# Reordered loads, a fused exponential and chained quadrant differences in an attention and two-layer MLP kernel

## The chip, the cores and the metric

One core of a Trainium2 chip runs the whole program in a single launch. The metric is the device time of that launch in microseconds, from runs of the whole kernel; a profile of one more execution shows where the time lies.

## What is computed

Chunked attention with eight memory keys per head, and behind it two gated MLP layers without a residual. Cut to what matters:

```python
# q, k, v: (4, 8, 768, 64); mem_k, mem_v: (4, 8, 8, 64)
for c in range(24):                       # chunks of 32 queries, window 16 left, 8 right
    scores = 0.125 * q_c @ concat(mem_k, k_ctx).T
    scores = scores - max(scores, axis=-1, keepdims=True)
    a = exp(scores)
    a = a / (sum(a, axis=-1, keepdims=True) + 1e-9)
    out_c = a @ concat(mem_v, v_ctx)
x = out.transpose(0, 2, 1, 3).reshape(3072, 512)
h = x @ w_in;  x = (h * clip(h + 3, 0, 6) / 6) @ w_out        # 512 -> 2048 -> 512
h = x @ w_in2; x = max(0.01 * h, h) @ w_out2
```

## The kernel before

**Arithmetic.** The four matrix products of the MLP are done by a Strassen-Winograd scheme of seven products over 2x2 quadrants, and each fp32 product is made of three matmuls: an operand is split into a rounded high part (`w_hi`, `o_hi`, a cast on ScalarE) and the remainder (`w_lo`, `o_lo`, a subtraction on VectorE). A product of the up layers (L647) is 6 matmuls of 384 columns, a unit of the down layers (L714) 12. The first eight weight chunks of the first layer are used for "plain" units (L602, 12 matmuls, no Strassen), which need only the four raw weight blocks of their chunk, not the sums.

**Order.** Every engine runs a list written out by hand, and semaphores tie the lists together. Four stretches follow one another: the opening, then `up(0)`, `down(0)`, `up(1)`, `down(1)`. Sequences 1 to 3 of the attention are interleaved into `up(0)`; the opening does sequence 0, in twelve groups of 64 queries.

**The opening.** For group n TensorE does `turn(n)` (transposes the probabilities, L568), then a plain unit or four warm-up matmuls on zeroed data (`warm`, L586), `scores(n + 3)` (L556), `mix(n)` (probabilities times values, L579), and another plain unit. Plain unit 0 follows `mix(6)`, units 1 and 2 lie in group 7, and so on to units 9 and 10 in group 11 (`ALONE_UNITS`); units 2c and 2c + 1 use weight chunk c. VectorE does `normalise(n)`, the gates of the plain units, `centre(n + 2)` (row maximum and subtraction) and `low_F` of a weight chunk. ScalarE does `turned(n)` (copies the transposed probabilities), `exponentiate(n + 2)`, `evict_x(n)`, the activations of the plain units (`bend_plain`) and `high_F` of a chunk. `FIRST_HIGH` and `FIRST_LOW` say behind which group each chunk is cast and subtracted. All loads of the opening are issued by SyncE in one list: `load_qk` (queries and keys), `load_v`, `load_raw` (a weight chunk, two buffers: chunk c waits until `low_F(c - 2)` is done, `wF_ready`) and `store_plain`; a wait in that list holds everything behind it.

**Down layers.** Units run over (batch b, operation op, u), op in the order 2, 1, 3, 6, 7, 5, 4 with u = 0 to 3. `high_d` and `low_d` split each operand, 7 units ahead. VectorE also makes the quadrant differences in place, `make_td(kind)`: T0 = D - B, T1 = B - A, T2 = A + T0, T3 = C - T2. Kinds 0, 1 and 2 are made behind the `low_d` of op 3, kind 3 behind op 7. `g_block` and `G_PLACE` say in which of four places a quadrant lies.

**The turn of the layers.** Behind the last units of `down(0)` ScalarE and VectorE split the seven operands of the next layer (`high_u`, `low_u`), and the first weight chunks of that layer (`high_01`, `high_2`, `high_S`, `low_...`). GpSimd makes the four sums of a chunk in `w_sum`, which is one buffer: it starts the next chunk when `low_S` has read the last. ScalarE also issues `load_raw(2, c)`, which waits for buffers in its own list.

Of the kernel before, what the change touches and what calls it, by code (L numbers as in the profile page):

```python
# [30 lines left out]
ROLE = {1: A_, 2: C_, 3: D_, 4: C_, 5: B_, 6: A_, 7: D_}  # L31
T_OF = {7: 0, 5: 1, 6: 2, 4: 3}
# [88 lines left out]
def attention_mlp_mlp(nc, dims, qk_t, v_w, w_laid, x2_dram, g_dram, out):  # L121
# [10 lines left out]
    with ExitStack() as ctx:  # L132
# [36 lines left out]
        row_sum = sb("row_sum", [P, PAIRS], AT + 27168)  # L169
# [23 lines left out]
        max_ready = sem("max_ready")  # L193
        centred = sem("centred")
# [78 lines left out]
        def t_count_d(m, b, kind, u):  # L273
            return T_BASE["D", m] + 16 * b + (12 + u if kind == 3 else 3 * u + kind) + 1
# [42 lines left out]

        def g_block(b, role, u):
            return G[:, G_PLACE[(role + b) % 4], 2 * u:2 * u + 2, :]
# [73 lines left out]
        def _(sp):  # L393
# [19 lines left out]
            def load_g(m, b, role, u):  # L413
                sp.dma_start(g_block(b, role, u), g_dram[m, b, role, 2 * u:2 * u + 2].rearrange(
                    "c p t -> p c t")).then_inc(g_loaded[(role + b) % 4][u], 16)
# [19 lines left out]
            def up(m):  # L435
                for s in range(U_SLOTS):
# [111 lines left out]
        def _(pe):  # L548
            def scores(n):
                pe.wait_ge(qk_loaded[group_slot(n)], 16 * group_round(n))  # L550
                if n >= 2:
                    pe.wait_ge(centred, n - 1 if n < GPS else n)
# [173 lines left out]
            for n in range(GPS):  # L726
# [4 lines left out]
                else:  # L731
                    warm(4)
# [13 lines left out]
        def _(act):  # L746
            def exponentiate(n):
                act.wait_ge(centred, n + 1)
# [76 lines left out]
            def high_d(m, n):  # L825
# [7 lines left out]
                else:  # L833
                    act.wait_ge(g_loaded[(ROLE[op] + b) % 4][u], 16 * (NB * m + b + 1))
                nc.scalar.copy(o_hi[:, n % RING], g_block(b, ROLE[op], u)).then_inc(o_hi_ready, 1)  # L835

# [38 lines left out]
            def up(m):  # L875
                for s in range(U_SLOTS):
# [12 lines left out]
                    if m == 0:  # L889
# [44 lines left out]
            def down(m):  # L934
# [3 lines left out]
                for n in range(RING, ND + RING):  # L938
# [11 lines left out]
                    elif m == 0:  # L950
# [16 lines left out]
            exponentiate(0)  # L967
            exponentiate(1)
            for n in range(GPS):
# [6 lines left out]
                if n + 2 < GPS:  # L976
                    exponentiate(n + 2)
# [12 lines left out]
        def _(dve):  # L990
            per_key = [P, PAIRS, KEYS]

            def centre(n):
                s = ps[:, score_bank(n), 0:PAIRS * KEYS].rearrange("p (a b) -> p a b", a=PAIRS)
                dve.wait_ge(scored, n + 1)
                if n >= 2:
                    dve.wait_ge(centred, n - 1)
                nc.vector.reduce_max(row_max[:, n % 2], s, AX_X).then_inc(max_ready, 1)
                dve.wait_ge(max_ready, n + 1)
                nc.vector.tensor_tensor(probs_of(n), s, row_max[:, n % 2].unsqueeze(2).to_broadcast(per_key),  # L1000
                                        ALU.subtract).then_inc(centred, 1)

            def normalise(n):
                s = probs_of(n)
                dve.wait_ge(exped, n + 1)
                nc.vector.reduce_sum(row_sum[:], s, AX_X).then_inc(sum_ready, 1)
                dve.wait_ge(sum_ready, n + 1)
                nc.vector.tensor_scalar_add(row_sum[:], row_sum[:], EPS).then_inc(sum_eps, 1)
# [306 lines left out]
```

## Time and profile before

| | us |
|---|---|
| median of 3 runs | 1080.63 (1076.28 to 1080.84) |
| the profiled execution, its own time | 1080.31 |
| its span, first to last instruction | 1078.5 |
| TensorE busy in the span | 1058.6 |
| VectorE busy | 836.5 |
| ScalarE busy | 526.0 |
| GpSimd busy | 113.9 |

The span leaves out 1.8 us ahead of the first instruction and behind the last. TensorE's busy time counts matmuls that overlap and the warm-up matmuls too, so what it leaves idle is a lower bound on what could be saved.

### The profile page before, as it was taken

Reading aid. Unit: us, or ns where it says so; the run is one execution under the profiler, and the core shown is the slowest. Engines: PE = TensorE matmul, PEld = TensorE weight load, DVE = VectorE, ACT = ScalarE, POOL = GpSimd, SP = SyncE. Lnnn points to the kernel's source line nnn. Section 1 sums busy time; section 2 is a strip of 40 time slices with the busy share of each in tenths; the row PEclk is TensorE's granted clock in tenths of the full one; section 3 lists DMA queues with packets and bytes.
Section 4 is the critical chain, followed back from the end, with each engine's and each line's share of the span. In section 5 each row is a group of like instructions: output and inputs, shape, how many; then the busy total and the mean of one; then the engine's idle time right before and its main releaser. Section 6 shows DMA issues by size and latency. Waiting matters only on the chain.

```text
span 1078.5 us, 18846 instructions
## 1 busy us (share of the span) xinstructions
PE 1058.6 (98%) x7196; PEld 1029.8 (95%) x7196; DVE 836.5 (78%) x1269; ACT 526.0 (49%) x863; POOL 113.9 (11%) x134
## 2 busy tenths in 40 slices
PE   8899999999999989999999899999999999999998
PEld 6798999999999989999999899999999999999998
DVE  6667899797698995958587799485798987768593
ACT  3454566565576744444444455242455544444441
POOL 0001312000024400000000341000124100000000
PEclk9899999999999999999999999999999999999999
DMA  8667656445358645261612453424468352525301
GB/s 207 190 194 208 198 167 196 151 141 172 98 181 278 203 140 198 84 208 40 198 73 74 174 178 126 160 103 161 149 213 276 128 191 89 205 88 194 100 30 44
DMA packets 91785, 167.41 MB, mean 155 GB/s; under 512 B 8656, under 2 KB 74192, under 8 KB 91184
## 3 DMA queue, kind: packets, MB, share of 16 engines
q1 hardware_dynamic: 87088, 149.42, 42.5%
q10 hardware_dynamic: 4608, 16.78, 4.8%
q8 instruction: 58, 0.95, 0.4%
q14 instruction: 31, 0.25, 0.1%
HBM read 103.25 MB, written 62.91 MB: 154 GB/s over the span
## 4 chain that ended last, share of the span: by engine, by line
PE 88%; DVE 6%; DMA 3%; issue 1%; ACT 1%; POOL 0%; SPq 0%; ACTq 0%; DVEq 0%; POOLq 0%
PE ps L714 40%; PE ps L647 35%; PE ps L602 6%; PE ps L556 3%; PE ps L579 2%; PE ps L568 2%; DMA w_raw<-in_w_up 1%; DMA first_qk<-in_qk_t 1%; DVE o L1073 1%; DVE g L1111 1%; DMA w_raw<-in_w_down 1%; DVE s L1104 1%; DVE o L1067 0%; DVE w_lo L1042 0%; DVE d L1176 0%
## 5 line engine op out<-in xcount | busy, mean ns | idle before, releaser
L714 PE MATMUL ps<-o,w_hi 128*128 128x384 f32 x1792 | 454.9, 334 | 4.0 <-issue 2.3
L647 PE MATMUL ps<-o,w_hi 128*128 128x384 f32 x1568 | 403.0, 338 | 3.3 <-ACT s L841 2.9
L714 PEld LDWEIGHTS ps<-o,w_hi 128*128 128x128 f32 x1792 | 323.2, 188 | 5.5 <-issue 2.9
L714 PE MATMUL ps<-o,w_lo 128*128 128x384 f32 x896 | 299.3, 334 | 0.0
L835 ACT CAST o<-G 128x768 fp32r<-128x768 f32 x224 | 186.2, 837 | 217.5 <-PE ps L714 174.1
L647 PEld LDWEIGHTS ps<-o,w_hi 128*128 128x128 f32 x1568 | 282.1, 188 | 8.1 <-issue 4.6
L1073 DVE TENSOR_TENSOR o<-G,o 128x768 fp32r<-128x768 f32 x224 | 213.7, 969 | 98.0 <-ACT o L835 97.9
L647 PE MATMUL ps<-o,w_lo 128*128 128x384 f32 x784 | 263.0, 335 | 0.0
L714 PEld LDWEIGHTS ps<-o,w_lo 128*128 128x128 f32 x896 | 168.2, 188 | 0.0
L647 PEld LDWEIGHTS ps<-o,w_lo 128*128 128x128 f32 x784 | 147.7, 188 | 0.0
L1104 DVE TENSOR_TENSOR s<-s,ps 128x384 f32<-128x384 f32 x168 | 90.7, 550 | 58.1 <-PE ps L647 57.5
L538 POOL TENSOR_TENSOR w_sum<-w_raw 128x256 f32<-128x256 f32 x32 | 27.5, 860 | 725.1 <-DVE w_lo L1042 375.4
L602 PE MATMUL ps<-o,w_hi 128*128 128x384 f32 x256 | 68.8, 350 | 0.0
L849 ACT COPY s<-ps 128x384 f32<-128x384 f32 x56 | 26.8, 478 | 59.9 <-PE ps L647 59.9
L870 ACT ACTIVATE g<-s,half 128x384 f32<-128x384 f32 x72 | 43.7, 616 | 22.7 <-DVE s L1104 22.6
L1122 DVE SCALAR_TENSOR_TENSOR g<-s 128x384 f32<-128x384 f32 x96 | 53.2, 586 | 0.0
L755 ACT COPY probs_T<-ps 96x512 f32<-96x512 f32 x48 | 27.9, 582 | 49.8 <-PE ps L579 38.0
L602 PEld LDWEIGHTS ps<-o,w_hi 128*128 128x128 f32 x256 | 45.5, 191 | 2.0
L800 ACT CAST w_hi<-w_sum 128x1024 fp32r<-128x1024 f32 x32 | 33.5, 1046 | 25.7 <-PE ps L647 12.9
L602 PE MATMUL ps<-o,w_lo 128*128 128x384 f32 x128 | 43.6, 341 | 0.0
L1111 DVE SCALAR_TENSOR_TENSOR g<-g,s 128x384 f32<-128x384 f32 x72 | 39.8, 569 | 2.0 <-ACT g L870 2.0
L1176 DVE TENSOR_TENSOR d<-d,ps 128x768 f32<-128x768 f32 x34 | 31.6, 948 | 11.2 <-PE ps L714 5.7
(70 smaller groups left out, 1032.3 us busy)
## 6 DMA issues: line engine op xcount, KB each, us to landing
g_dram<-g SPq DMA_DIRECT2D x256, 192.0 KB, 2.1
G<-g_dram SPq DMA_DIRECT2D x128, 384.0 KB, 4.6
qk<-in_qk_t SPq DMA_DIRECT2D x42, 330.0 KB
w_raw<-in_w_up ACTq DMA_DIRECT2D x16, 512.0 KB, 4.3
w_raw<-in_w_down ACTq DMA_DIRECT2D x16, 512.0 KB, 5.1
v_win<-in_v_w SPq DMA_DIRECT2D x42, 192.0 KB, 4.2
x<-d SPq DMA_DIRECT2D x16, 384.0 KB, 2.3
x<-x SPq DMA_DIRECT2D x4, 1536.0 KB, 6.8
```

The costliest lines, as they stand in the source:

```text
L556: last = nc.tensor.matmul(ps[hh * QT:(hh + 1) * QT, score_bank(n), p * KEYS:(p + 1) * KEYS], src[:, h * QT:(h + 1) * QT], src[:, H * QT + ...
L602: last = nc.tensor.matmul(ps[:, plain_bank(k), 0:TH], wt, ot, start=(kh == 0 and kt == 0 and i == 0), stop=(kh == 1 and kt == 1 and i == 2 ...
L647: last = nc.tensor.matmul(ps[:, u_bank(J, op), 0:TH], wt, ot, start=(n == 0 and op in (1, 2, 5)), stop=(n == 5), skip_group_check=True)
L714: last = nc.tensor.matmul(ps[:, banks.start + e, 0:TH], wt, ot, start=(fresh and c == 0 and i == 0), stop=(c == CH - 1 and i == 2), skip_g ...
L800: nc.scalar.copy(w_hi[:, c, 3:7, :], w_sum[:]).then_inc(wS_hi, 1)
L835: nc.scalar.copy(o_hi[:, n % RING], g_block(b, ROLE[op], u)).then_inc(o_hi_ready, 1)
L870: nc.scalar.activation(g[:, n % 4, :], U_H[blk](J), ACT.Relu, bias=half[:], scale=1.0 / 6.0).then_inc(bent, 1)
L1073: nc.vector.tensor_tensor(o_lo[:, n % RING], g_block(b, ROLE[op], u), o_hi[:, n % RING].bitcast(F32), ALU.subtract).then_inc(o_ready, 1)
L1104: nc.vector.tensor_tensor(s, s, ps[:, bank, 0:TH], ALU.add).then_inc(summed[blk], 1)
L1111: nc.vector.scalar_tensor_tensor(out=tile, in0=tile, scalar=1.0, in1=h, op0=ALU.min, op1=ALU.mult).then_inc(gated, 1)
L1122: nc.vector.scalar_tensor_tensor(out=tile, in0=h, scalar=0.01, in1=h, op0=ALU.mult, op1=ALU.max).then_inc(gated, 1)
L1176: nc.vector.tensor_tensor(tile[0][:], tile[1][:], d_block(bank), ALU.add).then_inc(done, 1)
```

## The change

Both ends of the program's hand-written order are changed, and no product of the MLP is added or removed.

In the opening, SyncE's list puts the window loads of groups 2 to 8 ahead of the weight chunks, and weight chunks 0 to 2 ahead of the last window loads; chunk c is cast and subtracted behind a later group, and chunk 7 in the first slots of `up(0)`. The subtraction of the row maximum moves into the exponential: VectorE makes minus the scaled maximum (`bias_ready`), and ScalarE reads the scores from PSUM in four pieces, one for each pair of heads, with that bias and with the row sum as a second output (`first_exponentiate`). A group's scores bank is then free when its four exponentials are done, and VectorE's row sum goes. `warm(4)` becomes `warm(3)`.

In the down layers T1 is made from T2 (D - T2 = B - A) behind op 6, and T0 is written over B instead of D, so op 5 reads D's block and op 7 reads B's; the places of the quadrants are exchanged accordingly. At the turn, `load_raw(2, 3)` moves from ScalarE's last steps of `down(0)` to slot 7 of `up(1)`, and `low_S(2, 0)` stands one step sooner and ahead of `low_2`.

```diff
+D_ROLE = {1: A_, 2: C_, 3: D_, 4: C_, 5: D_, 6: A_, 7: B_}
...
+        def g_place(b, role):
+            return G_PLACE[(role if b % 2 == 0 else 3 - role)]
...
@@ SyncE, up(0) and the opening
                         store_plain(10)
+                        load_v(GPS + 2)
...
             load_qk(0)
             load_qk(1)
-            load_qk(2)
-            load_v(0)
-            for n in range(3, 9):
+            for n in range(2, 9):
                 load_qk(n)
-                load_v(n - 2)
-                if n in (4, 6):
-                    load_raw(sp, -1, n // 2 - 2)
+                if n < 8:
+                    load_v(n - 2)
+            load_raw(sp, -1, 0)
+            load_v(6)
+            load_qk(9)
+            load_raw(sp, -1, 1)
             load_v(7)
+            load_qk(10)
+            load_raw(sp, -1, 2)
             load_v(8)
+            load_qk(11)
             for n in range(9, GPS):
-                load_qk(n)
                 load_v(n)
-            load_raw(sp, -1, 2)
+            store_plain(0)
+            load_qk(GPS)
             load_raw(sp, -1, 3)
-            load_qk(GPS)
-            store_plain(0)
-            load_qk(GPS + 1)
-            load_raw(sp, -1, 4)
             for n in range(8, GPS):
                 store_plain(2 * n - 15)
                 store_plain(2 * n - 14)
-                if n == 8:
-                    load_qk(GPS + 2)
-                else:
-                    load_v(GPS + n - 9)
-                if n < GPS - 1:
-                    load_raw(sp, -1, n - 3)
+                if n < 10:
+                    load_qk(GPS + n - 7)
+                else:
+                    load_v(GPS + n - 10)
+                load_raw(sp, -1, n - 4)
@@ TensorE, scores and the opening
-                if n >= 2:
-                    pe.wait_ge(centred, n - 1 if n < GPS else n)
+                if n > GPS:
+                    pe.wait_ge(centred, n - GPS)
+                elif n >= 2:
+                    pe.wait_ge(first_exped, PAIRS * (n - 1))
...
-                    warm(4)
+                    warm(3)
@@ ScalarE
+            def first_exponentiate(n):
+                act.wait_ge(bias_ready, n + 1)
+                for p in range(PAIRS):
+                    nc.scalar.activation(probs_of(n)[:, p, :], ps[:, score_bank(n), p * KEYS:(p + 1) * KEYS], ACT.Exp,
+                                         bias=row_max[:, n % 2, p:p + 1], scale=SCALE,
+                                         accum_out=row_sum[:, n % 2, p:p + 1]).then_inc(first_exped, 1)
...
-                nc.scalar.copy(o_hi[:, n % RING], g_block(b, ROLE[op], u)).then_inc(o_hi_ready, 1)
+                nc.scalar.copy(o_hi[:, n % RING], g_block(b, D_ROLE[op], u)).then_inc(o_hi_ready, 1)
...
+                        if s == 3:
+                            high_F(7)
...
+                    if m == 1 and s == 7:
+                        load_raw(act, 2, 3)
...
                             load_raw(act, 2, 2)
-                            load_raw(act, 2, 3)
-
-            FIRST_HIGH = {3: 0, 4: 1, 6: 2, 7: 3, 8: 4, 9: 5, 10: 6, 11: 7}
+
+            FIRST_HIGH = {6: 1, 7: 2, 8: 3, 9: 4, 10: 5, 11: 6}
...
-                    exponentiate(n + 2)
+                    first_exponentiate(n + 2)
+                if n == 5:
+                    high_F(0)
                 evict_x(n)
@@ VectorE, centre and normalise
+                if n < GPS:
+                    nc.vector.tensor_scalar_mul(row_max[:, n % 2], row_max[:, n % 2], -SCALE).then_inc(bias_ready, 1)
+                    return
...
-                dve.wait_ge(exped, n + 1)
-                nc.vector.reduce_sum(row_sum[:], s, AX_X).then_inc(sum_ready, 1)
-                dve.wait_ge(sum_ready, n + 1)
+                if n < GPS:
+                    dve.wait_ge(first_exped, PAIRS * (n + 1))
+                else:
+                    dve.wait_ge(exped, n - GPS + 1)
+                    nc.vector.reduce_sum(row_sum[:, n % 2], s, AX_X).then_inc(sum_ready, 1)
+                    dve.wait_ge(sum_ready, n - GPS + 1)
...
@@ VectorE, make_td and its place
-                    nc.vector.tensor_tensor(d, d, bb, ALU.subtract).then_inc(t_made, 1)
-                elif kind == 1:
-                    nc.vector.tensor_tensor(bb, bb, a, ALU.subtract).then_inc(t_made, 1)
+                    nc.vector.tensor_tensor(bb, d, bb, ALU.subtract).then_inc(t_made, 1)
                 elif kind == 2:
                     dve.wait_ge(t_made, t_count_d(m, b, 0, u))
-                    nc.vector.tensor_tensor(a, a, d, ALU.add).then_inc(t_made, 1)
+                    nc.vector.tensor_tensor(a, a, bb, ALU.add).then_inc(t_made, 1)
+                elif kind == 1:
+                    dve.wait_ge(t_made, t_count_d(m, b, 2, u))
+                    nc.vector.tensor_tensor(d, d, a, ALU.subtract).then_inc(t_made, 1)
...
                             make_td(m, b, 0, u)
+                            make_td(m, b, 2, u)
+                        elif op == 6:
                             make_td(m, b, 1, u)
-                            make_td(m, b, 2, u)
...
+                            low_F(6)
+                        if s == 4:
                             low_F(7)
...
                         if i == 3:
+                            low_S(2, 0)
                             low_2(2, 0)
                             low_2(2, 1)
-                        if i == 4:
-                            low_S(2, 0)
-
-            FIRST_LOW = {4: 0, 5: 1, 7: 2, 8: 3, 9: 4, 10: 5, 11: 6}
+
+            FIRST_LOW = {5: 0, 7: 1, 8: 2, 9: 3, 10: 4, 11: 5}
```

## Rows read from the trace of the kernel before

**Rows 1.** Timeline of the opening: start us, us, engine, line, op [idle before, releaser]

```profile
13.56 0.88 PE L556 MATMUL ps<-first_qk 66*64 66x96 f32 x16
...
16.34 0.88 PE L556 MATMUL ps<-first_qk 66*64 66x96 f32 x16
...
26.38 0.88 PE L556 MATMUL ps<-first_qk 66*64 66x96 f32 x16 [1.28 <-DMA first_qk<-in_qk_t]
...
33.58 0.88 PE L556 MATMUL ps<-qk 66*64 66x96 f32 x16
...
43.41 0.69 PE L579 MATMUL ps<-probs_T,first_v 96*64 96x64 f32 x16 [2.71 <-ACT probs_T L755]
```

**Rows 2.** Chain that ended last, in the opening: start us, us, what

```profile
21.39 0.92 PE ps L586 x4
...
26.25 15.57 DMA w_raw<-in_w_up
...
44.10 3.46 PE ps L602 x12
...
68.13 6.44 PE ps L602 x36
```

**Rows 3.** Stretches: us, busy of PE, PEld, DVE, ACT, POOL, PEclk, DMA share, GB/s

```profile
20.00:30.00 10.00, 8.70 (x114) 7.05 (x109) 8.09 (x16) 5.82 (x11) 0.00 (x0) 0.89 0.81 209
...
28.00:30.00 2.00, 2.00 (x8) 1.60 (x6) 1.60 (x3) 1.99 (x4) 0.00 (x0) 0.50 0.98 252
```

**Rows 4.** Waits of TensorE, 300 to 420 us, then 820 to 1079 us: total, times, longest

```profile
PE ps L714 <- DVE o L1073: 1.7, 2, 1.1
PE ps L714 <- issue: 1.2, 1, 1.2
...
PE ps L714 <- issue: 1.1, 1, 1.1
```

**Rows 5.** Timeline at the turn of the layers; then two stretches, columns as in Rows 3

```profile
601.85 4.18 ACTq L386 DMA_DIRECT2D w_raw<-in_w_up  x2
...
606.70 0.59 PE L647 MATMUL ps<-o,w_hi 128*128 128x384 f32 x2 [2.88 <-ACT s L841]
...
607.00:609.00 2.00, 2.00 (x11) 2.00 (x10) 1.68 (x2) 1.61 (x3) 0.00 (x0) 0.76 0.59 229
609.00:611.00 2.00, 2.00 (x8) 2.00 (x7) 2.00 (x4) 1.00 (x2) 0.11 (x1) 0.50 0.49 197
```

**Rows 6.** Chain that ended last, start of down(0)

```profile
380.22 0.87 DVE G L1083
```

**Rows 7.** DMA issues, 0 to 75 us: KB each, median us to landing

```profile
w_raw<-in_w_up SPq DMA_DIRECT2D x8, 512.0 KB, 9.2
...
first_qk<-in_qk_t SPq DMA_DIRECT2D x6, 330.0 KB
...
first_v<-in_v_w SPq DMA_DIRECT2D x6, 192.0 KB, 19.6
```

**Rows 8.** Groups by shape, 0 to 75 us: busy us, mean ns, idle before

```profile
L769 ACT CAST w_hi<-w_raw 128x1024 fp32r<-128x1024 f32 x8 | 8.4, 1048 | 6.5 <-DMA w_raw<-in_w_up 6.5
L780 ACT ACTIVATE g<-ps,half 128x384 f32<-128x384 f32 x13 | 7.6, 582 | 2.0 <-PE ps L602 2.0
L755 ACT COPY probs_T<-ps 96x512 f32<-96x512 f32 x12 | 7.0, 582 | 7.5 <-PE ps L568 7.5
...
L764 ACT COPY x<-ps 128x256 f32<-128x256 f32 x12 | 4.5, 372 | 15.8 <-PE ps L579 15.8
...
L966 ACT ACTIVATE first_act<-half 128x1 f32<-128x1 f32 x1 | 0.2, 203 | 0.0
```

**Rows 9.** Timeline of the first slots of up(0)

```profile
71.53 1.22 DVE L1019 TENSOR_TENSOR w_lo<-w_raw,w_hi 128x1024 fp32r<-128x1024 f32 x1
...
74.61 0.58 ACT L780 ACTIVATE g<-ps,half 128x384 f32<-128x384 f32 x1 [0.78 <-PE ps L602]
...
77.61 0.88 PE L556 MATMUL ps<-qk 66*64 66x96 f32 x16
```

More of the change, by code:

```diff
@@ L168, in attention_mlp_mlp @@
         row_max = sb("row_max", [P, 2, PAIRS], AT + 27136)
-        row_sum = sb("row_sum", [P, PAIRS], AT + 27168)
+        row_sum = sb("row_sum", [P, 2, PAIRS], AT + 27168)
         row_inv = sb("row_inv", [P, 2, PAIRS], AT + 27200)
@@ L193, in attention_mlp_mlp @@
         max_ready = sem("max_ready")
+        bias_ready = sem("bias_ready")
+        first_exped = sem("first_exped")
         centred = sem("centred")
@@ L273, in t_count_d @@
         def t_count_d(m, b, kind, u):
-            return T_BASE["D", m] + 16 * b + (12 + u if kind == 3 else 3 * u + kind) + 1
+            return T_BASE["D", m] + 16 * b + {0: 2 * u, 2: 2 * u + 1, 1: 8 + u, 3: 12 + u}[kind] + 1
         def bent_count(m, J, blk):
@@ L316, in attention_mlp_mlp @@
         G_PLACE = (1, 3, 0, 2)
+        def g_place(b, role):
+            return G_PLACE[(role if b % 2 == 0 else 3 - role)]
         def g_block(b, role, u):
-            return G[:, G_PLACE[(role + b) % 4], 2 * u:2 * u + 2, :]
+            return G[:, g_place(b, role), 2 * u:2 * u + 2, :]
         def y_block(blk):
@@ L414, in load_g @@
                 sp.dma_start(g_block(b, role, u), g_dram[m, b, role, 2 * u:2 * u + 2].rearrange(
-                    "c p t -> p c t")).then_inc(g_loaded[(role + b) % 4][u], 16)
+                    "c p t -> p c t")).then_inc(g_loaded[g_place(b, role)][u], 16)
             def g_in_dram(m, b):
@@ L746, in _ @@
         def _(act):
+            def first_exponentiate(n):
[4 more added lines that the diff above has]
+                                         accum_out=row_sum[:, n % 2, p:p + 1]).then_inc(first_exped, 1)
             def exponentiate(n):
-                act.wait_ge(centred, n + 1)
+                act.wait_ge(centred, n - GPS + 1)
                 nc.scalar.activation(probs_of(n), probs_of(n), ACT.Exp, scale=SCALE).then_inc(exped, 1)
@@ L833, in high_d @@
                 else:
-                    act.wait_ge(g_loaded[(ROLE[op] + b) % 4][u], 16 * (NB * m + b + 1))
-                nc.scalar.copy(o_hi[:, n % RING], g_block(b, ROLE[op], u)).then_inc(o_hi_ready, 1)
+                    act.wait_ge(g_loaded[g_place(b, D_ROLE[op])][u], 16 * (NB * m + b + 1))
+                nc.scalar.copy(o_hi[:, n % RING], g_block(b, D_ROLE[op], u)).then_inc(o_hi_ready, 1)
             def snap1(m, J):
@@ L961, in down @@
                             load_raw(act, 2, 2)
-                            load_raw(act, 2, 3)
-            FIRST_HIGH = {3: 0, 4: 1, 6: 2, 7: 3, 8: 4, 9: 5, 10: 6, 11: 7}
+            FIRST_HIGH = {6: 1, 7: 2, 8: 3, 9: 4, 10: 5, 11: 6}
             act.wait_ge(half_set, 1)
             nc.scalar.activation(first_act[:], half[:], ACT.Exp)
-            exponentiate(0)
-            exponentiate(1)
+            first_exponentiate(0)
+            first_exponentiate(1)
             for n in range(GPS):
@@ L995, in centre @@
                 dve.wait_ge(scored, n + 1)
-                if n >= 2:
-                    dve.wait_ge(centred, n - 1)
+                if n >= GPS + 2:
+                    dve.wait_ge(centred, n - GPS - 1)
+                elif n >= 2:
+                    dve.wait_ge(first_exped, PAIRS * (n - 1))
                 nc.vector.reduce_max(row_max[:, n % 2], s, AX_X).then_inc(max_ready, 1)
                 dve.wait_ge(max_ready, n + 1)
+                if n < GPS:
+                    nc.vector.tensor_scalar_mul(row_max[:, n % 2], row_max[:, n % 2], -SCALE).then_inc(bias_ready, 1)
+                    return
                 nc.vector.tensor_tensor(probs_of(n), s, row_max[:, n % 2].unsqueeze(2).to_broadcast(per_key),
@@ L1004, in normalise @@
                 s = probs_of(n)
-                dve.wait_ge(exped, n + 1)
-                nc.vector.reduce_sum(row_sum[:], s, AX_X).then_inc(sum_ready, 1)
-                dve.wait_ge(sum_ready, n + 1)
-                nc.vector.tensor_scalar_add(row_sum[:], row_sum[:], EPS).then_inc(sum_eps, 1)
+                if n < GPS:
[4 more added lines that the diff above has]
+                    dve.wait_ge(sum_ready, n - GPS + 1)
+                nc.vector.tensor_scalar_add(row_sum[:, n % 2], row_sum[:, n % 2], EPS).then_inc(sum_eps, 1)
                 dve.wait_ge(sum_eps, n + 1)
@@ L1011, in normalise @@
                     dve.wait_ge(probs_ready, n - 1)
-                nc.vector.reciprocal(row_inv[:, n % 2], row_sum[:]).then_inc(inv_ready, 1)
+                nc.vector.reciprocal(row_inv[:, n % 2], row_sum[:, n % 2]).then_inc(inv_ready, 1)
                 dve.wait_ge(inv_ready, n + 1)
@@ L1072, in low_d @@
                 dve.wait_ge(o_hi_ready, o_count_d(m, n))
-                nc.vector.tensor_tensor(o_lo[:, n % RING], g_block(b, ROLE[op], u), o_hi[:, n % RING].bitcast(F32),
+                nc.vector.tensor_tensor(o_lo[:, n % RING], g_block(b, D_ROLE[op], u), o_hi[:, n % RING].bitcast(F32),
                                         ALU.subtract).then_inc(o_ready, 1)
```

2 lines of the change are left out of this document (1 added, 1 removed).

## The prediction

> **What bounds the kernel now.** I read the page's busy times first, then TensorE's waits stretch by stretch, then the chain of waits and the timeline where TensorE was idle or slow. TensorE is busy 1058.6 of 1078.5 us, so nothing elsewhere matters unless TensorE waits for it, or does work that could go. Such places are few. In the opening it waits 1.28 us for a query and key window ahead of `scores(7)` and 2.71 us ahead of `mix(7)` [rows 1]; the second wait is ScalarE's, stuck in `high_F(2)` until weight chunk 2 lands, 15.57 us after its issue [rows 2]. After each wait the granted clock falls to its lower level (0.50 in 28 to 30 us) [rows 3], and a plain unit of 12 matmuls takes 3.46 us instead of 6.44 / 3 = 2.15 [rows 2]. At the start of `down(0)` TensorE waits 1.7 + 1.2 us for operands that VectorE makes, at the start of `down(1)` 1.1 [rows 4]. At the turn of the layers it waits 2.88 us for `snap1`, which stands on ScalarE behind the issue of two weight loads that lasts 4.18 us, and the clock falls again to 0.76 and 0.50 [rows 5]. Nearly everything else runs back to back: what the change moves there is hidden by TensorE.
>
> **The change part by part.** The sum is made against the profiled execution, 1080.31 us, 0.3 us under the median of 1080.63, so it serves for both.
>
> *Quadrant differences.* Before, VectorE makes `low_d` and three differences for each unit of op 3: four steps of 0.87 us [rows 6], 3.5 us, where TensorE needs about 2.1 us for a unit. After, it makes `low_d` and two, 2.6 us; the third comes behind op 6, whose units then cost VectorE 1.74 us, under 2.1. The four units shed 3.5 us of VectorE's lead time, more than the 1.7 + 1.2 us and the 1.1 us that TensorE lost [rows 4]. Over the four units VectorE is still late by 0.5 us a unit at most, which the lead of the first (one unit, 2.1 us) covers. What is late next is unit 15, behind a sum of `d`: I find it some 0.2 us early. The exchanged places are refilled in the same order, at the same steps, so no load moves. Gain 2.9 + 1.1 = **4.0**; bounds 2.5 and 4.0.
>
> *Turn of the layers.* With `load_raw(2, 3)` gone from ScalarE's list, `snap1` follows `load_raw(2, 2)`, whose buffer has long been read, and is done before TensorE ends its last unit. The 2.88 us go, and with them the low clock: 2 x (0.24 + 0.50) = 1.5 us in the four microseconds behind the wait [rows 5]. The other inputs of that product are ready: `low_S(2, 0)` stands sooner, so the sums of the next chunk start sooner by about one `low_u` and two small `low_2`. Late next is the moved load itself: issued in slot 7, about 606 us, as late as it was before. Behind its wait for GpSimd's sums are queued a few snapshots that TensorE needs 3 us later. Gain **4.4**; bounds 2.4 (the sums hold up slots 4 to 7) and 4.5.
>
> *Opening, groups 3 to 9.* A group took 16.34 - 13.56 = 2.78 us [rows 1]; the four warm-up matmuls of it take 0.92 [rows 2], so with three it is 2.55, and `scores(9)` could start at 13.56 + 6 x 2.55 = 28.9 us instead of 33.58 [rows 1]. Its window must have landed: group 7's landed at about 26.3 behind 8 windows of keys, 5 of values and 2 chunks, 8 x 0.338 + 5 x 0.197 + 2 x 0.524 = 4.74 MB; in the new order group 9's has 10, 7 and 1 up to itself, 5.28 MB. At 209 GB/s [rows 3, 7] that is 2.6 us later, 29.0. I take 29.0: **4.6** sooner.
>
> ScalarE must keep up. Instead of one exponential of 384 columns it does four of 96 with a bias and a sum, which the trace doesn't show. One costs between 0.203 (one column) and 0.582 (384 columns with a bias from a tile) [rows 8]; by columns it is nearer to the first, 0.30, so 1.2 us for four, bounds 0.8 and 2.3. With 0.58 and 0.37 for the two copies [rows 8] a group costs ScalarE 2.15 us, under 2.55: hidden. At the upper end it is 3.28 us, which is a rival below. VectorE sheds a subtraction and a row sum for one tiny product, off the path. The Trainium skill (ScalarE: Activation LUTs, section "What ACT_TABLE_LOAD costs") speaks against cutting an activation up: each one with a bias from a pointer costs about 280 ns before its columns. By it four cost 1.2 us, an estimate from that page; the 0.582 us row agrees with it (0.60).
>
> *Opening, groups 6 to 11.* From `scores(9)` at 33.58 to the end of plain unit 10, at 68.13 + 2.15 = 70.3, TensorE took 36.7 us [rows 1, 2]. Of these 2.71 were the wait and 3.46 - 2.15 = 1.3 the low clock behind it. So 32.7 us remain, and the unit would end at 61.7. Counted back from there, seven units of 2.15 and three times some 1.1 for `turn` and `mix` between them, unit 4, the first of chunk 2, is due at 43.3. Chunk 2 now has 11 windows of keys, 8 of values and 3 chunks up to itself, 6.86 MB, 2.12 more than the 4.74 above: landed at 26.3 + 10.1 = 36.4, in time by 6.9 us. The old wait goes. But chunk 3 is next on the list: by it 13 windows of keys, 12 of values, 4 chunks and a store have to land, 9.05 MB against the 7.99 MB by which chunk 2 landed at 41.8; 1.06 MB at 252 to 209 GB/s [rows 3] are 4.2 to 5.1 us, so 46.0 to 46.9. Behind it, in ScalarE's and VectorE's order, stand its cast (1.05), `turned(9)` (0.58), an activation (0.58) [rows 8], a gate and `low_F(3)` (1.22 [rows 9]), 4.0 us, so plain unit 6 starts at 50.0 to 50.9, where TensorE comes to it at 43.3 + 2 x 2.15 + 1.1 = 48.7: a new wait of 1.3 to 2.2. I take 2.0, since 252 GB/s is a short peak; bounds 0 and 4. Chunks 4 and 5 I find in time by one or two us. The opening ends at 63.7: sooner by 70.3 - 63.7 = **6.6**.
>
> *First slots of up(0).* Chunk 6 is now subtracted in slot 0, which ends at 71.53 + 1.22 = 72.75 on the old clock [rows 9], but plain unit 12 needs it at 68.13 + 2 x 2.15 = 72.4 [rows 2]: about 0.4 lost. `high_F(7)` stands behind the activation at 74.61 (0.58 us) [rows 9] and `low_F(7)` ahead of `centre(12)`: 75.2 + 0.4 + 1.05 + 1.2 + a gate and `centre` of 1.6 = 79.5 at least, and `scores(13)`, which needs `centre(12)`, came at 77.61 [rows 9], 78.0 with the shift: 1.5 lost. Together **-2.0**; bounds -3.5 (the clock falls) and 0. The store queue and `load_v(14)`, moved behind two stores, have some 20 us to spare.
>
> Sum: 4.0 + 4.4 + 6.6 - 2.0 = 13.0; 1080.3 - 13.0 = 1067.3, say **1067**.
>
> **The rivals.** *The wait for weights only moves.* Chunk 3 lands later than reckoned (a chunk took 9.2 us in the median, at worst 15.57 [rows 2, 7]), plain unit 6 waits 4 us, the clock falls behind that wait and behind the one in slot 5, 1.3 us each as before: 2.0 + 1.3 + 1.3 more, 1072. For it: the transfers are at 0.81 to 0.98 of their engines all the while [rows 3], and the bytes are the same. Against it: chunk 3 is asked for 8 us sooner than in the old order.
>
> *ScalarE bounds the attention groups.* With 0.58 for each of four exponentials a group takes it 2.33 + 0.95 = 3.28 us; `scores(9)` comes at 13.56 + 6 x 3.28 = 33.2, the 4.6 us shrink to 0.4: 1071. The Trainium skill says of VectorE that an accumulator output makes two instructions (VectorE: DVE Perf Modes, section "Two Vector instructions with no wait between them"); if ScalarE's does too, the price is nearer this end, and no row here shows it.
>
> *Nothing new waits.* Chunk 3 in time and `centre(12)` hidden: 4 us less, 1063.
>
> *Slower.* One mechanism: the two-buffer ring of weight chunks in SyncE's list. A buffer's round is landing + cast and subtraction with what stands between, some 3.3 us; two buffers give a chunk each (landing + 3.3) / 2. A group of two plain units takes about 5.4. At 9.2 us landing it is 6.3, nearly hidden. At 15.57 it is 9.4: 4 us late for each of chunks 2 to 5, and 1.3 of low clock each, 21 us, 1088. It decides against the old kernel's time plus half a per cent from about 14 us of landing on. Against it: the long landing was that of a chunk behind six windows, and the new order has two or three transfers ahead of one.
>
> *The moved weight loads of the turn hold ScalarE after all* is inside the bounds of that part.
>
> **How the numbers follow.** Forecast 1067 (from 1064.5 to 1070): 0.58. The wait moves, 1072: 0.20. ScalarE bounds, 1071: 0.06. Nothing new waits, 1063: 0.10. Slower, 1088: 0.03; the rest, 0.03, lies about 1077. The range runs from 1062 to 1074 and leaves out the last two, the upper part of the second and the lower part of the fourth. A measurement here tells about 0.5% (5.4 us) from no change: faster by more, under 1075.2, 0.92; within, 0.05; slower, 0.03.
>
> **What would show it.** Opening: `scores(9)` at 28 to 30 us, no wait ahead of `mix(7)`, the unit behind `mix(9)` waiting for chunk 3 at about 48 us, plain unit 10 done at 62 to 65. Slots 2 to 5 of `up(0)`: TensorE waits ahead of `scores(13)` for `centre(12)`. Start of both down layers: no wait of TensorE at units 10 to 12. Turn: `snap1` done before the last unit, clock 1.00 throughout. I am wrong if four exponentials take over 1.6 us, if chunk 3 lands after 49 us of the new time, or if slot 7's load holds the snapshots.

## The result, and the profile after

The changed kernel took **1071.4 us** in the median of 14 runs (1069.5 to 1076.4), the kernel before 1078.8 in its 14 (1075.1 to 1080.8): a ratio of 0.9937, with a 95% interval of 0.9925 to 0.9948, some 7 us less. The forecast was 1067, its range 1062 to 1074. The profiled execution took 1072.2, its span 1070.4.

The page of the changed kernel: its span, the busy time of the engines, and the chain that ended last, by engine.

```profile
span 1070.4 us, 18904 instructions
...
PE 1055.5 (99%) x7189; PEld 1028.1 (96%) x7189; DVE 828.2 (77%) x1257; ACT 536.5 (50%) x947; POOL 116.5 (11%) x134
...
PE 92%; DVE 2%; DMA 2%; issue 1%; ACT 1%; SPq 1%; POOL 0%; DVEq 0%; POOLq 0%
```

The waits of TensorE in the changed kernel (us in total, times, longest; the 1.7 of L594 is at the start and is there in the kernel before too):

```profile
PE ps L576 <- DVE probs L1042: 4.9, 2, 4.5
PE ps L594 <- DVE w_lo L1263: 1.7, 1, 1.7
PE ps L564 <- DVE probs L1025: 1.7, 2, 1.4
PE ps L655 <- DVE s L1133: 0.8, 3, 0.5
PE ps L564 <- DMA first_qk<-in_qk_t: 0.6, 1, 0.6
PE ps L722 <- issue: 0.4, 1, 0.4
PE ps L610 <- DVE w_lo L1047: 0.3, 1, 0.3
```

The waits of [rows 4] are down to the 0.4 of L722. At the turn, `snap1` (L856) is copied right behind the weight load that stays ahead of it, the first product of `up(1)` (L655) follows the last unit (L722) without a gap, and the clock stays up (the stretches below), where [rows 5] show 2.88 us of waiting and 0.50. Timeline of ScalarE's queue, ScalarE and TensorE:

```profile
599.00 0.33 ACTq L392 DMA_DIRECT2D w_raw<-in_w_up  x1
599.66 0.47 ACT L856 COPY s<-ps 128x384 f32<-128x384 f32 x1
...
600.62 0.34 PE L722 MATMUL ps<-o,w_lo 128*128 128x384 f32 x1
600.80 0.51 PE L655 MATMUL ps<-o,w_hi 128*128 128x384 f32 x2
```

The stretches around and behind that first product, at 600.80 (columns as in rows 3; [rows 5] show the ones behind 606.70, where it came before):

```profile
600.00:602.00 2.00, 2.00 (x13) 2.00 (x12) 1.25 (x2) 0.97 (x2) 1.92 (x3) 1.00 0.88 254
602.00:604.00 2.00, 2.00 (x12) 1.76 (x11) 2.00 (x2) 1.44 (x3) 0.53 (x1) 1.00 0.01 2
604.00:606.00 2.00, 1.96 (x12) 1.91 (x12) 2.00 (x4) 0.88 (x2) 0.05 (x1) 1.00 0.86 220
```

The two waits of [rows 1] are gone as well, but the opening has a longer one, 4.46 us ahead of `turn(6)`. Timeline of TensorE, `scores(8)` to `scores(9)`:

```profile
25.00 0.88 PE L564 MATMUL ps<-first_qk 66*64 66x96 f32 x16
25.71 0.64 PE L587 MATMUL ps<-probs_T,first_v 96*64 96x64 f32 x16
30.81 1.09 PE L576 MATMUL ps<-ident,probs 128*96 128x128 f32 x4 [4.46 <-DVE probs L1042]
31.55 1.63 PE L594 MATMUL ps<-w_lo 128*128 128x512 f32 x3
33.11 1.55 PE L564 MATMUL ps<-qk 66*64 66x96 f32 x16
```

`scores(8)` comes 5.5 us sooner than before (25.00, where it was at 30.46; 1.8 of this is there at `scores(3)`, 11.80 against 13.56), `scores(9)` only 0.5 (33.11, where [rows 1] has 33.58). What TensorE waited for is seen on VectorE (timeline):

```profile
23.94 0.17 DVE L1023 TENSOR_SCALAR row_max<-row_max 128x4 f32<-128x4 f32 x1
28.65 1.22 DVE L1047 TENSOR_TENSOR w_lo<-w_raw,w_hi 128x1024 fp32r<-128x1024 f32 x1 [4.54 <-ACT w_hi L784]
29.79 0.16 DVE L1036 TENSOR_SCALAR row_sum<-row_sum 128x4 f32<-128x4 f32 x1
...
30.20 0.56 DVE L1042 TENSOR_TENSOR probs<-probs,row_inv 128x384 f32<-128x384 f32 x1
```

Ahead of that stand ScalarE's cast and the landing of weight chunk 0, in the chain that ended last:

```profile
6.98 20.57 DMA w_raw<-in_w_up
27.57 1.05 ACT w_hi L784
...
35.51 3.77 PE ps L610 x12
```

VectorE idles 4.54 us in front of `low_F(0)` (L1047), which needs `high_F(0)` (L784), which needs the chunk, landed at 27.57. Only behind it in VectorE's order does `normalise(6)` come (L1036 to L1042), for which `turn(6)` waits; its exponentials had been done since 23.7. In the kernel before `low_F(0)` stood in the same way ahead of `normalise(5)`, but waited only 0.67 us there: its chunk was loaded behind five windows of keys, and now behind nine. During the wait the granted clock falls, it stays low behind it, and plain unit 0 takes 3.77 us (last line) where the prediction has 2.15. Stretches of the changed kernel:

```profile
28.00:30.00 2.00, 0.00 (x0) 0.00 (x0) 1.32 (x3) 1.72 (x3) 0.00 (x0) 0.62 0.73 227
30.00:32.00 2.00, 1.19 (x5) 1.17 (x6) 1.93 (x5) 0.06 (x1) 0.00 (x0) 0.50 0.82 202
...
36.00:38.00 2.00, 2.00 (x8) 2.00 (x7) 0.00 (x0) 0.88 (x1) 0.00 (x0) 0.50 0.72 171
38.00:40.00 2.00, 2.00 (x13) 1.95 (x12) 0.00 (x0) 0.24 (x1) 0.00 (x0) 0.82 0.46 114
```

In the first slots of `up(0)`, `scores(13)` waits for `centre(12)`, which stands behind `low_F(7)`, as forecast. VectorE, then TensorE (timelines; [rows 9] have `scores(13)` without a wait):

```profile
74.90 1.23 DVE L1047 TENSOR_TENSOR w_lo<-w_raw,w_hi 128x1024 fp32r<-128x1024 f32 x1 [1.82 <-ACT w_hi L784]
...
77.10 0.56 DVE L1025 TENSOR_TENSOR probs<-ps,row_max 128x384 f32<-128x384 f32 x1
...
77.80 0.88 PE L564 MATMUL ps<-qk 66*64 66x96 f32 x16 [1.37 <-DVE probs L1025]
```

### The profile page after: what moved, and what is told of

Read it like the earlier page. It is cut to its first block, busy times and chain, and to the rows that moved or that the text cites. A ratio compares the mean times of both kernels' runs of the same rounds, so it can differ in the third digit from the quotient of the medians.

```text
span 1070.4 us, 18904 instructions
## 1 busy us (share of the span) xinstructions
PE 1055.5 (99%) x7189; PEld 1028.1 (96%) x7189; DVE 828.2 (77%) x1257; ACT 536.5 (50%) x947; POOL 116.5 (11%) x134
## 4 chain that ended last, share of the span: by engine, by line
PE 92%; DVE 2%; DMA 2%; issue 1%; ACT 1%; SPq 1%; POOL 0%; DVEq 0%; POOLq 0%
PE ps L722 44%; PE ps L655 36%; PE ps L610 6%; PE ps L564 3%; PE ps L587 2%; DMA w_raw<-in_w_up 2%; PE ps L576 2%; DVE w_lo L1047 0%; SPq L403 0%; DVE s L1133 0%; ACT g L795 0%; DVE o L1095 0%; DVE g L1140 0%; ACT w_hi L784 0%; SPq L408 0%
## 5 line engine op out<-in xcount | busy, mean ns | idle before, releaser
L722 PE MATMUL ps<-o,w_hi 128*128 128x384 f32 x1792 | 454.8, 334 | 0.4 <-issue 0.4
L655 PE MATMUL ps<-o,w_hi 128*128 128x384 f32 x1568 | 402.3, 337 | 0.9 <-DVE s L1133 0.8
L722 PEld LDWEIGHTS ps<-o,w_hi 128*128 128x128 f32 x1792 | 323.6, 188 | 0.7 <-issue 0.7
L722 PE MATMUL ps<-o,w_lo 128*128 128x384 f32 x896 | 299.6, 334 | 0.0
L655 PEld LDWEIGHTS ps<-o,w_hi 128*128 128x128 f32 x1568 | 281.0, 188 | 5.9 <-issue 2.5
L655 PE MATMUL ps<-o,w_lo 128*128 128x384 f32 x784 | 262.6, 335 | 0.0
L722 PEld LDWEIGHTS ps<-o,w_lo 128*128 128x128 f32 x896 | 168.3, 188 | 0.0
L655 PEld LDWEIGHTS ps<-o,w_lo 128*128 128x128 f32 x784 | 147.3, 188 | 0.0
L770 ACT COPY probs_T<-ps 96x512 f32<-96x512 f32 x48 | 27.9, 582 | 52.7 <-PE ps L587 37.8
L1070 DVE TENSOR_TENSOR w_lo<-w_sum,w_hi 128x1024 fp32r<-128x1024 f32 x32 | 39.0, 1218 | 2.6 <-ACT w_hi L815 2.6
```

What stands on the lines that cost most here:

```text
L655: last = nc.tensor.matmul(ps[:, u_bank(J, op), 0:TH], wt, ot, start=(n == 0 and op in (1, 2, 5)), stop=(n == 5), skip_group_check=True)
L722: last = nc.tensor.matmul(ps[:, banks.start + e, 0:TH], wt, ot, start=(fresh and c == 0 and i == 0), stop=(c == CH - 1 and i == 2), skip_g ...
L1070: nc.vector.tensor_tensor(w_lo[:, c, 3:7, :], w_sum[:], w_hi[:, c, 3:7, :].bitcast(F32), ALU.subtract).then_inc(wS_ready, 1)
```

## The experiments

**Theory:** the late parts give all of the gain; the opening gives nothing, because `low_F(0)` in front of `normalise(6)` makes TensorE wait, and the low clock behind that wait takes the rest. **Rivals:** transfers or ScalarE's four exponentials bound the opening, so that no order of VectorE helps; or the late parts gave less than 8.4 us and the opening made up for it.

The table gives four marks in us of each profiled execution: the start of `scores(9)`, `scores(12)` and `scores(15)`, and what is left from there to the end of the span. The last column is the median of the timed runs with the ratio to the kernel before and its interval. Each ratio is to runs of the kernel before made beside it, whose median lay between 1077.9 and 1079.4 us, so small differences are read from the ratios.

| kernel | scores(9) | scores(12) | scores(15) | rest | median, ratio |
|---|---|---|---|---|---|
| before | 33.58 | 74.50 | 86.43 | 992.1 | 1078.8 |
| after | 33.11 | 73.25 | 86.92 | 983.5 | 1071.4, 0.9937 (0.9925 to 0.9948) |
| late_only | 33.23 | 71.80 | 83.45 | 983.3 | 1070.2, 0.9923 (0.9907 to 0.9939) |
| quad_only | 34.21 | 72.63 | 84.20 | 988.6 | 1074.9, 0.9963 (0.9950 to 0.9975) |
| turn_only | 32.79 | 73.84 | 85.99 | 987.7 | 1073.1, 0.9958 (0.9943 to 0.9973) |
| lowF0_after_norm6 | 30.91 | 70.03 | 83.72 | 982.9 | 1068.9, 0.9909 (0.9889 to 0.9929) |
| lowF7_behind_centre | 32.67 | 73.40 | 85.03 | 983.2 | 1070.0, 0.9921 (0.9905 to 0.9938) |
| warm_fill | 30.12 | 67.72 | 81.42 | 983.8 | 1069.6, 0.9914 (0.9897 to 0.9931) |
| both_cures | 29.46 | 70.20 | 81.77 | 983.4 | 1067.0, 0.9886 (0.9870 to 0.9903) |
| unfused | 28.70 | 67.12 | 80.88 | 983.5 | 1066.7, 0.9891 (0.9874 to 0.9908) |
| key9_first | 27.95 | 70.36 | 82.24 | 983.6 | 1067.1, 0.9902 (0.9885 to 0.9918) |
| cures_and_warm | 30.56 | 68.14 | 82.02 | 984.0 | 1066.6, 0.9882 (0.9868 to 0.9896) |
| norm12_first | 30.28 | 67.86 | 78.57 | 984.6 | 1063.8, 0.9870 (0.9855 to 0.9885) |

The rest behind `scores(15)` is what the late parts decide: 992.1 without them, 982.9 to 984.6 with both. (For `open_only` the marks are left out: its profiled execution, at 1085.6 us, was 5 us over its median.)

**The late parts alone, and the opening alone.** `late_only` is the kernel before with the quadrant differences and the turn changed, `open_only` the rest of the diff; no line is new.

> The kernel before with the quadrant differences and the turn of the layers changed, the opening left as it was. Theory (the new opening gave nothing: about 0.5 us lost at 208 us of the span): 1070 to 1071, as fast as the whole change. Rival (the opening gave its share and the late parts gave less than their 8.4 us): 1074 to 1077. Either way TensorE should have no wait at units 10 to 12 of both down layers and none for snap1.

> The kernel before with the new opening alone. Theory (turn(6) waits some 4.5 us for normalise(6), which stands on VectorE behind low_F(0), and the low clock behind it eats the rest): 1078 to 1080, within 1 us of the kernel before. Rival (the opening gives the 4.6 us net that the prediction reckoned): 1074.

`late_only` has a ratio of 0.9923, -8.3 us, where the whole change has 0.9937. `open_only` took 1080.1, a ratio of 1.0020 (1.0007 to 1.0033): **2.2 us slower** than before. Measured so, the new opening costs 1.5 to 2.2 us; the theory's sign holds, its size (within 1 us) was too kind. The wait is there (timeline of TensorE, `open_only`):

```profile
35.72 1.09 PE L572 MATMUL ps<-ident,probs 128*96 128x128 f32 x4 [3.07 <-DVE probs L1037]
```

**Each late part alone.** Again no new line.

> The kernel before with the quadrant differences changed alone. Theory (the prediction's term of 4.0 us): 1074.5 to 1075.5 beside 1078.8 of the kernel before, no wait of TensorE over 0.5 us at the start of either down layer. Rival (the lower bound of that term, 2.5 us, because another operand is late): 1076 to 1077. What is left of the gain of both late parts is then the turn's, about 4.4 by the prediction.

> The kernel before with the turn of the layers changed alone. Theory (the prediction's term: 2.88 us of waiting and 1.5 us of low clock): 4.4 us less than the kernel before, 1074 to 1075 beside 1078.5 to 1079.3; no wait at the first product of up(1), the clock at 1.00 from 590 to 612 us. Rival (the moved load holds up the snapshots in slots 4 to 7, or the clock stays low all the same): 1076 to 1077.

Both came as the theory had it: ratios of 0.9963 and 0.9958 are -4.0 and -4.5 us, together -8.5, and `late_only` measured -8.3: they add. (The median of `turn_only`, 1073.1, is below the 1074 expected because the kernel before took 1077.9 beside it.) The rest column says the same: 3.5 and 4.4 us less. `turn_only` holds the clock at 1.00 (two stretches; its first product of `up(1)` came at 602.84):

```profile
600.00:605.00 5.00, 5.00 (x31) 5.00 (x30) 4.61 (x5) 2.90 (x4) 4.04 (x4) 1.00 0.36 105
605.00:607.00 2.00, 2.00 (x13) 2.00 (x12) 2.00 (x3) 1.48 (x4) 0.00 (x0) 1.00 0.57 72
```

`quad_only` leaves no wait over 0.4 us of the ones of [rows 4] (waits, 300 to 420 us; from 820 us on there is none):

```profile
PE ps L718 <- issue: 0.4, 1, 0.4
```

**`low_F(0)` behind `normalise(6)`**, on the changed kernel:

```diff
-            FIRST_LOW = {5: 0, 7: 1, 8: 2, 9: 3, 10: 4, 11: 5}
+            FIRST_LOW = {7: 1, 8: 2, 9: 3, 10: 4, 11: 5}
...
                 normalise(n)
+                if n == 6:
+                    low_F(0)
```

> The changed kernel with one step of VectorE moved: low_F(0) right behind normalise(6) instead of ahead of it. Theory (it is VectorE's order that made TensorE wait ahead of turn(6)): turn(6) comes at about 26.4 us, and the wait moves in part to mix(6), since turned(6) stands on ScalarE behind the cast high_F(0) and lands at 30.4: about 2 us of the 4.46 stay and the clock falls less long: 1066 to 1069. Rival (transfers bound the stretch, the next window or chunk is late instead): 1071 to 1072, with the wait now a wait for a DMA.

1068.9, a ratio of 0.9909, inside the theory's numbers; its interval just touches that of the whole change. `turn(6)` comes at 27.01 without a wait, so VectorE's order was the cause. But what I had named as next was wrong: `mix(6)` does not wait, `scores(9)` does, for its window, as the rival said (timelines of TensorE and VectorE):

```profile
27.01 0.64 PE L576 MATMUL ps<-ident,probs 128*96 128x128 f32 x4
27.41 0.94 PE L594 MATMUL ps<-w_lo 128*128 128x512 f32 x3
30.91 0.88 PE L564 MATMUL ps<-qk 66*64 66x96 f32 x16 [2.57 <-DMA qk<-in_qk_t]
...
29.00 1.23 DVE L1047 TENSOR_TENSOR w_lo<-w_raw,w_hi 128x1024 fp32r<-128x1024 f32 x1 [3.97 <-ACT w_hi L784]
```

So 4.46 us of waiting became 2.57, and a second limit lies about two us under the first.

**`low_F(7)` behind `centre(12)`**, on the changed kernel:

```diff
-                        if s == 4:
-                            low_F(7)
...
                         for _, n in stages_at(s, 1, "S"):
                             centre(n)
+                        if s == 4:
+                            low_F(7)
```

> The changed kernel with low_F(7) behind centre(12) instead of ahead of it on VectorE, in slot 4 of up(0). Theory (the wait of 1.4 us ahead of scores(13) is VectorE waiting for ScalarE's cast of chunk 7 in front of centre(12)): the wait goes, 1069.5 to 1070.5. Rival (what needs low_F(7) is late by as much): no change, 1071 to 1072, with a wait of about 1 us ahead of the plain units of chunk 7.

1070.0, as the theory had it, though the intervals overlap. The trace settles it: `scores(13)` follows without a wait, and `scores(12)` to `scores(15)` take 85.03 - 73.40 = 11.63 us instead of 13.67.

```profile
76.51 0.88 PE L564 MATMUL ps<-qk 66*64 66x96 f32 x16
```

**Idle matmuls in the gap**, on the changed kernel; nothing else moves:

```diff
+                if n == 6:
+                    warm(14)
                 turn(n)
```

> The changed kernel with 14 idle matmuls of 512 columns (0.31 us each, 4.4 us in all) ahead of turn(6), where TensorE stands idle for 4.46 us; nothing else is touched, so operands come no sooner. Theory (the granted clock of 0.50 from 29 to 39 us follows from that idle time and costs about 3.5 us in plain units 0 and 1): the clock stays at 1.00 there and the time falls to 1067 to 1068.5. Rival (the time behind the wait is set by transfers and ScalarE, the clock costs nothing): 1071 to 1072, with the 3.5 us turning into waits of TensorE.

1069.6, 1.8 us less than the changed kernel by the medians and 2.5 by the ratios: less than expected, and the intervals overlap, so the times alone do not show it. The profiled execution was the fastest of the six, 1067.1 us; in its trace the mechanism is plain. TensorE is busy while it waits, and the clock stays up (stretches):

```profile
30.00:32.00 2.00, 2.00 (x36) 1.82 (x36) 1.26 (x4) 2.00 (x10) 0.00 (x0) 1.00 0.97 272
...
36.00:38.00 2.00, 2.00 (x37) 1.69 (x36) 1.84 (x4) 0.94 (x6) 0.00 (x0) 1.00 0.68 173
```

From `turn(6)` to `scores(10)` it takes 36.24 - 28.89 = 7.35 us; the changed kernel takes 41.75 - 30.81 = 10.94. Between these two executions the low clock costs 3.6 us there. `turn(6)` itself was 1.9 us sooner, since chunk 0 had landed by 25.45, so the gap to fill was shorter in this execution too; that part is not the clock's.

**Both steps moved.** The second edit as above; the first, with ScalarE's cast moved too:

```diff
                 turned(n)
                 if n == 6:
+                    high_F(0)
                     high_plain(1)
...
-                if n == 5:
-                    high_F(0)
...
                 if n == 6:
                     low_plain(0)
+                    low_F(0)
                     low_plain(1)
```

> The changed kernel with both steps of VectorE moved: low_F(0) behind normalise(6) and the first planes (with ScalarE's cast high_F(0) behind turned(6)), and low_F(7) behind centre(12). Theory (the two waits stand in different stages and add): the 1.9 to 2.5 us of the one and the 1.4 us of the other give 1067 to 1068; ahead of scores(9) a wait of about 2.5 us for its window stays, at 30.9 us. Rival (what the first gives is lost again when a later chunk lands too late, or at the start of up(0)): 1068.5 to 1070.

1067.0, a ratio of 0.9886, apart from the changed kernel's: the theory. The new opening now is 3 to 4 us better than the old (`late_only`, 1070.2, 0.9923), and the two intervals, just, do not overlap. What is left is the window's wait:

```profile
29.46 1.28 PE L564 MATMUL ps<-qk 66*64 66x96 f32 x16 [2.08 <-DMA qk<-in_qk_t]
```

**The exponential as before, the loads in the new order.** On `both_cures`: `centre`, `normalise` and `exponentiate` as the kernel before has them, for all groups.

> The kernel with both steps of VectorE moved, but with the exponential of the first twelve groups as before (VectorE subtracts the row maxima, one exponential of 384 columns, VectorE sums the rows); the new order of the loads stays. Theory (the window of group 9, which lands at 29.5 to 30.9 us, sets the pace up to there, so a group of 2.78 us is as good as one of 2.55): scores(9) starts at 30 to 31, and the time stays within 1.5 us of 1067: 1066.5 to 1068.5. Rival (the shorter group is where the gain of the moved steps comes from, VectorE now has too much in front of the planes and low_F(0)): 1069.5 to 1071.

1066.7 against 1067.0, and 0.9891 against 0.9886: no difference. `scores(3)` to `scores(8)` ran from 12.34 to 25.07 us, a group of **2.55 us with the old exponential** too; in the changed kernel they ran from 11.80 to 25.00, 2.64. `scores(9)` came at 28.70, sooner than I expected: its window landed then. So neither the fused exponential nor ScalarE bounds the groups; with three warm-up matmuls instead of four TensorE's own order does, once the loads come in time: it goes through these groups without a wait of note.

**The window ahead of the chunk**, on `both_cures`:

```diff
-            load_raw(sp, -1, 0)
             load_v(6)
             load_qk(9)
+            load_raw(sp, -1, 0)
```

> The kernel with both steps of VectorE moved, and SyncE's list changed at one place: value window 6 and key window 9 are loaded ahead of weight chunk 0 instead of behind it. Theory (the bytes land in the order of the list at about 200 GB/s, and that is what TensorE meets at 29 us): window 9 has 0.52 MB less in front, lands about 2.6 us sooner, and scores(9) no longer waits; chunk 0 has 0.52 MB more in front and lands about 2.6 us later, so plain unit 0 waits instead, until 33 to 34 us: 1066.5 to 1068.5, no gain. Rival (windows and chunks do not queue behind each other, the wait at scores(9) was one of its own): 1064.5 to 1066, with neither wait.

1067.1, no gain: the wait moved, as the theory has it. `scores(9)` waits 0.60 us for its window and plain unit 0 waits 2.04 for `low_F(0)` (timeline of TensorE). The chunk landed at 28.96 us, 1.4 later than the 27.57 of the changed kernel, where the theory has 2.6. This does not show how strictly the transfers queue: with one and the same list chunk 0 landed at 27.9 in `lowF0_after_norm6` and by 25.45 in `warm_fill`.

```profile
27.95 0.88 PE L564 MATMUL ps<-qk 66*64 66x96 f32 x16 [0.60 <-DMA qk<-in_qk_t]
...
31.34 1.01 PE L610 MATMUL ps<-o,w_hi 128*128 128x384 f32 x2 [2.04 <-DVE w_lo L1046]
```

**Eight more idle matmuls**, on `both_cures`:

```diff
-                    warm(3)
+                    warm(11 if n == 6 else 3)
```

> The kernel with both steps moved, and eight more idle matmuls (2.5 us) at step 6, ahead of scores(9), where TensorE would wait for the window of group 9. Theory (the transfers set when scores(9) starts, and the clock falls because of that wait): scores(9) starts as before at about 30.9, the clock stays at 1.00 between 32 and 36 us, 1.5 to 2 us less than with both steps moved alone: 1065 to 1066.5. Rival (the clock costs nothing here, chunk 1 or 2 bounds): 1067 to 1068.

Inconclusive by the time: 1066.6 against 1067.0. In the trace the clock is 1.00 from 28 to 40 us, and `scores(12)` comes 2.1 us sooner than in `both_cures`. But `scores(15)` comes 0.3 later: at `turn(12)` a wait that was 0.62 became 1.38, and behind it the next plain units ran at the low clock.

```profile
75.82 0.64 PE L576 MATMUL ps<-ident,probs 128*96 128x128 f32 x4 [1.38 <-DVE probs L1041]
```

**`normalise(12)` ahead of `centre(13)`**, on `cures_and_warm`:

```diff
+                        early = [n for _, n in stages_at(s, 3, "S") if n == GPS]
+                        for n in early:
+                            normalise(n)
                         for _, n in stages_at(s, 1, "S"):
                             centre(n)
...
                         for _, n in stages_at(s, 3, "S"):
-                            normalise(n)
+                            if n not in early:
+                                normalise(n)
```

> The kernel with both steps moved and the eight idle matmuls at step 6, with one more step of VectorE moved in up(0): normalise(12) ahead of centre(13) instead of behind it. Theory (turn(12) waits 0.6 to 1.4 us for normalise(12), and once the clock fell behind that wait): the wait goes, 1065 to 1066, the fastest of all. Rival (normalise(12) is set by ScalarE's exponential, and centre(13) is then late for scores(14)): 1066.5 to 1067.5.

**1063.8 us, a ratio of 0.9870 (0.9855 to 0.9885): faster than both kernels**, and a little under the theory's numbers, though the kernel before was fast beside it too (1077.9). `turn(12)` and `scores(14)` follow without a wait:

```profile
73.99 0.60 PE L576 MATMUL ps<-ident,probs 128*96 128x128 f32 x4
```

From `scores(12)` to `scores(15)` it took 10.71 us, in `cures_and_warm` 13.88. By the medians the gain is 2.7 us, by the ratios 1.3, and the intervals overlap, so what this wait is worth over many executions is not settled.

## Why the prediction was right or wrong

**Right: the range, the sign, and both late parts.** Quadrants: 4.0 forecast, 4.0 by the ratio of `quad_only`. Turn: 4.4 forecast, 4.5 by that of `turn_only`. New is one short wait, 0.45 us for `s` (VectorE) at 616.34 in `up(1)`; `late_only` and `turn_only` have it too, at 0.37 and 0.36, and the kernel before has not. What I named next at the turn, the moved load (issued at 603.24; the prediction's 606 is on the old clock, which is 3 us behind here), held up no snapshot.

**Right: the first slots of `up(0)`.** -2.0 forecast; `scores(12)` to `scores(15)` took 13.67 instead of 11.93, 1.7 more, and plain unit 12 waited 0.3 for `low_F(6)`.

**Wrong: the opening, 6.6 us forecast.** That the time still lies in the range is luck as far as the opening goes: the range held because the late parts were right and the bounds left room for this. Plain unit 10 was to end at 63.7 us and ended at 68.4; those 4.7 us are all but 0.2 of the miss of the profiled execution (1072.2 against 1067.3), and 4.1 of them stand at `scores(9)`. `scores(12)` came at 73.25 and 73.40 us with this order of VectorE (`after`, `lowF7_behind_centre`), and with the old opening at 71.80 to 74.50, 73.2 in the mean of four (`open_only`'s, 78.98, is left out as above): it gave nothing ahead of `up(0)`, and with the loss there it costs 1.5 to 2.2.

The step that failed is the one that set `scores(9)` at 29.0. I took a group as 2.55 us, which is right (2.55 to 2.64), and the window's landing at 29.0, which is fair (28.7 to 30.9 where TensorE waits for it). But I let groups 6 to 8 run on at that pace and never walked VectorE's order between them: the change puts `low_F(0)` at the end of group 5, and with it every later `normalise` behind the landing of chunk 0. The prediction's own count gives that landing: nine windows of keys, six of values and the chunk itself are 4.75 MB, and it has 4.74 MB landed at 26.3 us. With the 3.2 us that cast, subtraction and `normalise(6)` took here (27.57 to 30.77) `turn(6)` could not start before 29.5, and `scores(9)` 1.3 behind it, at 30.8 and not 29.0. The chunk landed 1.3 later than that (27.57), and from `turn(6)` to `scores(9)` the low clock took 2.3 instead of 1.3: 33.1, as measured. I had asked of each queue what a moved *load* is behind; of the moved *subtraction* I had not asked what stands behind it. The row to ask with was there: in [rows 2] ScalarE stands still in just this way, in `high_F(2)`. Moving the step shows it: with the same list of loads the time was 1068.9 without the wait at `turn(6)` (`lowF0_after_norm6`), and 1067.0 with `low_F(7)` moved too (`both_cures`).

**Wrong in its place, right in its kind: the rival "the wait for weights only moves", 1072.** I gave it 0.20 and put it at chunk 3. The wait came at chunk 0, three groups earlier, and the low clock behind it cost 3.6 us by the traces (1.8 to 2.5 by the times of `warm_fill`), not 1.3. The likeliest case's own range, 1064.5 to 1070, missed by 1.4; it is this rival's time that came true, by another wait than the one it names. At plain unit 6, where I had put a wait of 2.0 us for chunk 3, the whole list of waits has nothing, and this stayed so when `scores(12)` came 5 us sooner (`warm_fill`, `norm12_first`). The rest of that part of the sum was right: from `scores(9)` to the end of plain unit 10 `warm_fill` took 62.85 - 30.12 = 32.7 us, the prediction's 32.7 without the 2.0.

**ScalarE does not bound.** Four exponentials take about 1.4 us where I took 1.2 and set 1.6 as the limit (timeline, changed kernel, 19.98 to 21.03 for the last three):

```profile
19.98 0.33 ACT L758 ACTIVATE probs_first<-ps,row_max 128x96 f32<-128x96 f32 x1
20.20 0.20 ACT L758 ACTIVATION_READ_ACCUMULATOR probs_first<-ps,row_max 128x1 f32 x1
20.29 0.33 ACT L758 ACTIVATE probs_first<-ps,row_max 128x96 f32<-128x96 f32 x1
```

The Trainium skill (ScalarE: Activation LUTs, "What ACT_TABLE_LOAD costs") has some 280 ns per activation with a bias from a pointer, and 0.833 ns for each column: an estimate of 0.36 us for 96 columns, where this trace has 0.33. What its page on VectorE says of an accumulator output, that it makes two instructions (VectorE: DVE Perf Modes, "Two Vector instructions with no wait between them"), holds for ScalarE in this trace as well, at 0.20 us each; the two overlap, and one pair follows the next every 0.32 us.

**The base.** The sum was made against an execution of 1080.3 us, with `scores(12)` at 74.50; the three other executions of the old opening in the table have it at 71.80 to 73.84. The old opening's waits for transfers vary by some 3 us, and I counted those of one execution as if each had them. The forecast time does not hang on it, since the sum starts from the same execution; the size of the gain does: 1078.8 is the better base, and 1.5 of the 13 us were never there to win.

## What to carry to other kernels

When a change moves a step that waits for a transfer, walk the order of the engine it stands on and ask what is queued behind it until the transfer lands; do it for every engine in the chain, not only for the queue that issues the load. Where a gap in TensorE's work can't be closed, price it with the slow stretch behind it: here 4.46 us of gap cost 3.6 us more in the traces, and filling it with idle matmuls gave 1.8 to 2.5 us in the timed runs. Take the base of a sum from several executions where the stage in question waits for transfers.

## What the runs showed of the hardware

The clock. In the changed kernel TensorE was idle for 4.46 us, and the granted clock then was at its lower level (0.50, 1.2 GHz of 2.4) from 30 to 38 us, while TensorE was busy again from 30.8 on; with idle matmuls in the same place it never left 1.00 (`warm_fill`, 18 to 44 us). Behind gaps of 2.08 us (`both_cures`) and 2.04 us (`key9_first`) the clock fell too, with 0.50 in all stretches from 30 and 32 us to 36 us; behind one of 2.57 us (`lowF0_after_norm6`) only from 32 to 34 us in full; behind one of 1.01 us (`unfused`) it did not fall. So the length of the gap alone does not tell the length of the slow stretch. The 2.88 us at the turn brought a fall too [rows 5].

The landing times. With the same list, window 9 landed between 28.7 and 30.9 us in different executions, and from 18 to 30 us the transfers stood at 0.69 to 0.75 of their engines' time (`after`, `both_cures`), though more was asked for: in `both_cures` window 9 was issued at 8.69 and landed at 29.42. What holds them there no run here tells.
